# Attention, SoLU MLP and gated MLP on one core: work on w_mid, early weight sums, y sums and y's low parts moved between steps and between GpSimd and VectorE

### What does this kernel compute?

```python
# per batch and head: linear attention with a decayed state
for t in range(S):
    cur = einsum('bhd,bhe->bhde', u * k_t, v_t)
    y[:, :, t] = einsum('bhd,bhde->bhe', r_t, state + cur)
    state = w_t[..., None] * state + einsum('bhd,bhe->bhde', k_t, v_t)
# 3072 tokens, width 384
h = x @ w_in                                   # 384 -> 1024
solu = h * exp(h - max(h)) / sum(exp(h - max(h)))
y = layer_norm(solu) * g_ln @ w_out            # 1024 -> 384 (w_mid in the kernel)
out = (sigmoid(y @ w_gate) * (y @ w_val)) @ w_out2   # 384 -> 1536 -> 384
```

### Which lines change?

Two of the eight w_mid parts are made one step later, on ScalarE and on GpSimd. Of each early weight set, the sums 6, 7 and 14 are finished on VectorE. The first pair's y sums are made three to a step in four steps, where they were four to a step in three, and the low parts that follow come one step later. Some y sums and one wo part move between units, the loads of the next weights move within the last unit of a pair, and at each change of token pair the low parts of operands 0 to 3 are made on VectorE, in the last unit, where GpSimd made them. New semaphores that only count for these are left out below.

```diff
...
@@ -349,10 +353,10 @@
         RESULTS = ((2, 0), (2, 1), (0, 0), (1, 1), (1, 0), (0, 1))
         RAW_Y = {2: (0, 0), 3: (2, 1), 8: (1, 0), 9: (1, 1)}
         SUM_OF_STEP = {14: 0, 4: 1, 6: 2, 13: 3, 5: 4, 7: 5, 0: 6, 1: 7, 10: 8, 11: 9, 12: 10}
-        SUMS_IN_UNIT = ({2: (0, 2), 3: (2, 3), 4: (3, 6), 6: (6, 8), 7: (8, 11)},
+        SUMS_IN_UNIT = ({2: (0, 2), 3: (2, 3), 4: (3, 6), 5: (6, 7), 6: (7, 9), 7: (9, 11)},
                         {2: (0, 2), 3: (2, 5), 4: (5, 7), 5: (7, 9), 6: (9, 11)})
         WO_ORDER = (2, 0, 1, 5, 3, 4, 8, 6, 7, 11, 9, 10)
-        WO_IN_UNIT = {1: (0, 5), 2: (5, 6), 4: (6, 8), 5: (8, 9), 6: (9, 12)}
+        WO_IN_UNIT = {1: (0, 5), 2: (5, 6), 4: (6, 9), 6: (9, 12)}
         WO_FIRST = 7
         RESULT_READ = (6, 7, 10, 11, 12, 13)
         FIRST_Y = 16
@@ -514,10 +518,10 @@
             def change_super(s):
                 U = UNITS * s
                 for p in range(PRODUCTS):
-                    if p in (2, 4, 7):
-                        load_w_part(U, (2, 4, 7).index(p))
-                    if s == 1 and p in (5, 8, 10):
-                        i = SUMS_IN_UNIT[0][UNITS - 1][0] + (5, 8, 10).index(p)
+                    if p in (4, 6, 9):
+                        load_w_part(U, (4, 6, 9).index(p))
+                    if s == 1 and p in (3, 5):
+                        i = SUMS_IN_UNIT[0][UNITS - 1][0] + (3, 5).index(p)
                         store_sums(s, i, i + 1)
                     load_y_op(s, p)
 
@@ -654,18 +658,12 @@
                     add(early_lo_slot(k, 6, 2), raw[:, A02:A10 + 1, :], raw[:, A00:A12 + 1, :], ALU.subtract)
                     add(early_lo_slot(k, 8, 2), raw[:, A20:A22 + 1, :], raw[:, A01:A11 + 1:3, :], ALU.subtract)\
                         .then_inc(early_first_added, 1)
-                    pool.wait_ge(early_first_added, 2 * k + 1)
-                    add(early_lo_slot(k, 6), early_lo_slot(k, 6), raw[:, A20:A20 + 1, :])
-                    add(early_lo_slot(k, 7), early_lo_slot(k, 7), raw[:, A22:A22 + 1, :], ALU.subtract)\
-                        .then_inc(early_added, 1)
                 elif part == 1:
                     add(early_lo_slot(k, 10, 2), twice(A21), raw[:, A22:A11 + 1, :])
-                    add(early_lo_slot(k, 12, 2), twice(A02), raw[:, A11:A10 + 1:2, :])
-                    add(early_lo_slot(k, 14), raw[:, A01:A01 + 1, :], raw[:, A00:A00 + 1, :], ALU.subtract)\
+                    add(early_lo_slot(k, 12, 2), twice(A02), raw[:, A11:A10 + 1:2, :])\
                         .then_inc(early_first_added, 1)
+                else:
                     pool.wait_ge(early_first_added, 2 * k + 2)
-                    add(early_lo_slot(k, 14), early_lo_slot(k, 14), raw[:, A10:A10 + 1, :], ALU.subtract)
-                else:
                     add(early_lo_slot(k, 10, 2), early_lo_slot(k, 10, 2), raw[:, A01:A20 + 1, :], ALU.subtract)
                     add(early_lo_slot(k, 12), early_lo_slot(k, 12), raw[:, A12:A12 + 1, :])\
                         .then_inc(early_added, 1)
@@ -755,8 +753,11 @@
                 if live(m, 1) and not second and not (m == TILES):
                     make_bonus(m, p)
                 k, part = early_unit(m)
-                if k is not None or m >= FIRST_Y:
+                if m == 5 or k is not None or m >= FIRST_Y:
                     pool.wait_ge(ln_ready, 2 * (m - 2))
+                if m == 5:
+                    w_mid_lo_part(KF1 - 2)
+                    w_mid_lo_part(KF1 - 1)
                 if k is not None:
                     if part == 0:
                         add_early(k, 0)
@@ -764,12 +765,12 @@
                     else:
                         early_lo_part(k, 0)
                         early_lo_part(k, 1)
-                elif FIRST_Y <= m < FIRST_Y + 3:
-                    for q in range(3):
-                        sum_first_y(4 * (m - FIRST_Y) + q)
-                elif FIRST_Y + 4 <= m <= TILES:
-                    y_lo_part(3 * (m - FIRST_Y - 4))
-                    y_lo_part(3 * (m - FIRST_Y - 4) + 1)
+                elif FIRST_Y <= m < FIRST_Y + 4:
+                    sum_first_y(3 * (m - FIRST_Y))
+                    sum_first_y(3 * (m - FIRST_Y) + 1)
+                elif FIRST_Y + 5 <= m <= TILES + 1:
+                    y_lo_part(3 * (m - FIRST_Y - 5))
+                    y_lo_part(3 * (m - FIRST_Y - 5) + 1)
                 if live(m, 0):
                     at_least(pool, rk_loaded[p], loads_of(b, m, 16))
                     early = m < B
@@ -801,17 +802,20 @@
                         add_early(k, 2)
                     else:
                         early_lo_part(k, 2)
-                elif FIRST_Y <= m < FIRST_Y + 3:
-                    sum_first_y(4 * (m - FIRST_Y) + 3)
-                elif FIRST_Y + 4 <= m <= TILES:
-                    y_lo_part(3 * (m - FIRST_Y - 4) + 2)
+                elif FIRST_Y <= m < FIRST_Y + 4:
+                    sum_first_y(3 * (m - FIRST_Y) + 2)
+                elif FIRST_Y + 5 <= m <= TILES + 1:
+                    y_lo_part(3 * (m - FIRST_Y - 5) + 2)
                 if live(m, 2):
                     at_least(pool, var_ready, m - 1)
                     nc.gpsimd.tensor_tensor(rstd[:, :], var_eps[:, :], minus_half[:, :],
                                             ALU.pow).then_inc(rstd_ready, 1)
-                if m in (3, 4):
+                if m == 3:
                     for i in range(KF1 // 2):
-                        w_mid_lo_part((m - 3) * (KF1 // 2) + i)
+                        w_mid_lo_part(i)
+                if m == 4:
+                    for i in range(KF1 // 2, KF1 - 2):
+                        w_mid_lo_part(i)
 
             run_steps(step)
             make_bonus(TILES, TILES % 2)
@@ -851,15 +855,11 @@
                     for i in range(*WO_IN_UNIT.get(u, (0, 0))):
                         wo_lo_part(i)
                 if s < SUPERS:
-                    last_sum = s == 1 and u == UNITS - 1
-                    first_sum, end_sum = SUMS_IN_UNIT[s - 1].get(u, (0, 0))
-                    for i in range(first_sum, end_sum - last_sum):
+                    for i in range(*SUMS_IN_UNIT[s - 1].get(u, (0, 0))):
                         pool.wait_ge(product_done, PRODUCTS * U + 1)
                         sum_y(s, i)
                     if u == UNITS - 1:
-                        for p in range(PRODUCTS):
-                            if last_sum and p == 2:
-                                sum_y(s, end_sum - 1)
+                        for p in range(Y_ON_DVE, PRODUCTS):
                             if p in (4, 5, 7):
                                 pool.wait_ge(prod_ready, q + {4: 1, 5: 2, 7: 6}[p])
                             elif p in (11, 12, 13):
@@ -942,6 +942,9 @@
                     k, part = early_unit(n + 1)
                     if k is not None and part == 0:
                         early_hi_part(k, 0)
+                    if n == 4:
+                        w_mid_hi_part(KF1 - 2)
+                        w_mid_hi_part(KF1 - 1)
                     if not late_ln:
                         lnt_hi_part(n, 1)
                 if live(n, 1):
@@ -957,15 +960,18 @@
                     mean_and_square(n)
                 if live(n, 0) and not late_ln:
                     x_hi_part(n)
-                if n in (2, 3):
+                if n == 2:
                     for i in range(KF1 // 2):
-                        w_mid_hi_part((n - 2) * (KF1 // 2) + i)
+                        w_mid_hi_part(i)
+                if n == 3:
+                    for i in range(KF1 // 2, KF1 - 2):
+                        w_mid_hi_part(i)
                 k, part = early_unit(n + 1)
                 if k is not None and part == 0:
                     early_hi_part(k, 1)
                     early_hi_part(k, 2)
-                if FIRST_Y + 2 <= n < TILES - 1:
-                    for p in range(3 * (n - FIRST_Y - 2), 3 * (n - FIRST_Y - 1)):
+                if FIRST_Y + 3 <= n < TILES:
+                    for p in range(3 * (n - FIRST_Y - 3), 3 * (n - FIRST_Y - 2)):
                         y_hi_part(p)
 
             def y_hi_part(p, s=0):
@@ -983,7 +989,9 @@
                         act.wait_ge(w_stored[EARLY[k - 2]], 16)
                     whole = early_raw[k % 2][:, ops, :]
                 else:
-                    act.wait_ge(early_added, 2 * k + q)
+                    act.wait_ge(early_dve_added, k + 1)
+                    if q == 2:
+                        act.wait_ge(early_added, k + 1)
                     whole = early_plain[k % 2][:, ops, 1, :]
                 nc.scalar.copy(early_ops[k % 2][:, ops, 0, :], whole).then_inc(early_hi_made, 1)
 
@@ -1246,6 +1254,24 @@
                 nc.vector.tensor_tensor(x_lo[:, :, :].rearrange("p k t -> p (k t)"), xt_ps[:, 0:DM],
                                         x_hi[:, :, :].bitcast(fp32).rearrange("p k t -> p (k t)"),
                                         ALU.subtract).then_inc(x_lo_ready, 1)
+
```

(45 more changed lines are left out.)

### What does the profiler show before the change?

How to read it: one execution, slowest core, us unless ns; L and a number is a source line. 1 busy time by engine, 2 the same in 40 slices (tenths; PEclk the granted TensorE clock), 3 DMA queues, 4 the chain that set the end, 5 groups by cost and what they waited for, 6 DMA issues and landing times. The chain is left out here.

```text
span 771.3 us, 15513 instructions
## 1 busy us (share of the span) xinstructions
PE 743.7 (96%) x6082; PEld 617.4 (80%) x6082; DVE 592.8 (77%) x914; ACT 315.9 (41%) x590; POOL 370.2 (48%) x362
## 2 busy tenths in 40 slices
PE   7998999999999999999999999899999989999997
PEld 7777888888878888878878887588888768888886
DVE  6898889888878888755768686767868676776864
ACT  2383444444423545445333444534223452432322
POOL 5687888889788567603445546702212360000000
PEclk9999999999999999999999999999999999999999
DMA  8742545855664424342374368456543643542202
GB/s 272 218 150 83 165 148 185 285 184 164 250 218 133 145 83 144 122 157 93 108 308 146 145 218 303 161 225 231 192 151 130 249 161 142 188 161 103 102 1 82
DMA packets 40456, 129.34 MB, mean 168 GB/s; under 512 B 4416, under 2 KB 10176, under 8 KB 39744
## 3 DMA queue, kind: packets, MB, share of 16 engines
q1 hardware_dynamic: 40384, 128.36, 48.0%
HBM read 97.41 MB, written 30.93 MB: 166 GB/s over the span
## 5 line engine op out<-in xcount | busy, mean ns | idle before, releaser
L1513 PE MATMUL product_ps<-y_ops,w_ops 128*128 128x512 f32 x360 | 144.9, 402 | 8.0 <-DVE snaps L1349 3.5
L1514 PE MATMUL product_ps<-y_ops,w_ops 128*128 128x512 f32 x360 | 140.4, 390 | 0.0
L1515 PE MATMUL product_ps<-y_ops,w_ops 128*128 128x512 f32 x360 | 140.3, 390 | 0.0
L1513 PEld LDWEIGHTS product_ps<-y_ops,w_ops 128*128 128x128 f32 x360 | 67.5, 188 | 34.3 <-DVE gates L1349 7.2
L1349 DVE TENSOR_TENSOR snaps<-snaps,product_ps 128x512 f32<-128x512 f32 x96 | 63.4, 684 | 38.1 <-PE product_ps L1515 37.3
L1515 PEld LDWEIGHTS product_ps<-y_ops,w_ops 128*128 128x128 f32 x360 | 67.6, 188 | 14.4
L1028 ACT ACTIVATE gates<-gates 128x512 f32<-128x512 f32 x72 | 45.1, 632 | 78.5 <-DVE gates L1349 78.0
L1514 PEld LDWEIGHTS product_ps<-y_ops,w_ops 128*128 128x128 f32 x360 | 67.6, 188 | 11.5
L1349 DVE TENSOR_TENSOR snaps<-product_ps,snaps 128x512 f32<-128x512 f32 x72 | 49.5, 691 | 35.2 <-PE product_ps L1515 34.3
L602 POOL TENSOR_TENSOR y_ops<-y_ops_plain,y_ops 128x512 fp32r<-128x512 f32 x45 | 60.8, 1373 | 31.3 <-ACT y_ops L976 16.6
L1513 PE MATMUL mlp_ps<-lnt_hi,w_mid_hi 128*128 128x384 f32 x184 | 67.0, 364 | 0.0
(11 more groups left out here) (132 smaller groups left out, 1766.8 us busy)
## 6 DMA issues: line engine op xcount, KB each, us to landing
vrk_sb<-in_vrk SPq DMA_DIRECT2D x24, 672.0 KB, 6.2
w_ops<-w_scratch SPq DMA_DIRECT2D x21, 768.0 KB, 4.7
w_ops<-w_scratch SPq DMA_DIRECT2D x21, 640.0 KB, 7.2
rk_sb<-in_rk SPq DMA_DIRECT2D x24, 448.0 KB, 4.9
w_ops<-w_scratch SPq DMA_DIRECT2D x21, 512.0 KB, 5.7
w_scratch<-early_w_ops SPq DMA_DIRECT2D x5, 1920.0 KB, 8.1
y_sum_scratch<-y_stage SPq DMA_DIRECT2D x22, 256.0 KB, 5.0
y_ops_plain<-y_sum_scratch SPq DMA_DIRECT2D x22, 256.0 KB, 5.2
```

The costliest lines, as they stand in the source:

```text
L1513: nc.tensor.matmul(out_ap, hi, w_hi, start=first, stop=False, skip_group_check=skip_group_check)
L1514: nc.tensor.matmul(out_ap, hi, w_lo, start=False, stop=False, skip_group_check=skip_group_check)
L1515: return nc.tensor.matmul(out_ap, lo, w_hi, start=False, stop=last, skip_group_check=skip_group_check)
```

### How long did it take before?

| what | value |
| --- | --- |
| time, median of 3 runs | 774.88 us (773.9 to 775.98) |
| profiled execution, its own time | 773.04 us |
| span of the profile | 771.3 us |
| PE (TensorE matmul) busy | 743.7 us, 96% |
| DVE (VectorE) busy | 592.8 us, 77% |
| POOL (GpSimd) busy | 370.2 us, 48% |
| ACT (ScalarE) busy | 315.9 us, 41% |

### Faster or slower?

Change in run time: +1.3%.

| | before | after |
| --- | --- | --- |
| time, median of 4 runs | 774.71 us (773.9 to 775.98) | 785.21 us (784.01 to 786.2) |
| profiled span | 771.3 us | 784.1 us |
| first product of the second stage begins at | 338.5 us | 350.7 us |
| first to last product of the second stage | 414.2 us | 414.7 us |

The ratio is 1.0133, 95% interval 1.0112 to 1.0154: the changed kernel is 10.5 us slower. The two spans differ by 12.8 us, and 12.2 us of it is there when the second stage begins.

The account below looks back on a forecast made before the run. TensorE, busy 96% of the span, was taken to bound the kernel, so only its waits could be won. Terms of -2.0, -1.3, -0.7 and +0.5 us summed to -3.5 us, 771.4 us; it predicted 771.6 us, between 768.8 and 775.0 us.

Parts of the forecast that it names:

- slow case: Low parts on VectorE hold back product banks 2 us or more per change, adds delay y_sb 0.5 us in five steps: near 777.5 us.
- The step that failed: First stage, early weights: four adds moved from GpSimd cost VectorE about 0.8 us, before an operation for which it idles 0.67 us.
- the clock only as a gain: Granted clock of 0.57 between 222 and 226 us would go with the wait before it, for another 1.7 us.
- Two of the eight w_mid parts a step later, -2.0 us: First stage: about 2 us of ScalarE work moves to idle time, relieving the chain behind the longest y_sb wait; -2.0 us.
- Relief of GpSimd in the early steps, -1.3 us: Early-weight steps: adds of about 1.8 us leave GpSimd; half of five next-step y_sb waits of about 0.5 us go, -1.3 us.
- Three y sums in a step where there were four, -0.7 us: One y sum fewer per step shortens the 1.82 us wait at 222 us by about 0.7 us; the rest is a late load.
- Low parts of y on VectorE, +0.5 us for both changes of token pair: Token-pair changes: relieves the next unit's start, but costs VectorE 2.7 us among the unit's last results, 1.2 us idle; net +0.5 us.

Follow-up runs that it names:

- nothing moved to VectorE: Changed kernel with the early sums 6, 7, 14 and the low parts of y given back to GpSimd; w_mid, y sums and loads stay moved: 768.9 us, ratio 0.9941.

### Why was the prediction wrong?

The forecast was 771.6 us, 3.1 us faster than before, with a range up to 775.0 us and a chance of 0.09 for a slower kernel; measured were 785.21 us against 774.71 us. Two of its sums do not meet the figures given: its terms lead to 771.4 us, and those of its slow case (twice 2 us, five times 0.5 us, less 2.0 us) to 779.4 us and not 777.5 us.

**The main cause.** Four adds of 128 x 128 on VectorE, which GpSimd had done before, in each of five steps of the first stage, took 3.0 us together, because three of the four lasted until GpSimd's instruction beside them was over. They stand ahead of y_sb, for which TensorE then waited 2.06 to 2.54 us in each of the five steps, 11.4 us in all; behind three more waits than before the granted clock fell, for 1.7 us each. With these adds back on GpSimd and all else kept, the kernel took 769.59 us; with these adds as the only change to the kernel before it took 789.05 us; with GpSimd held until the adds are done it took 771.57 us, and the adds took 0.81 us.

**The step that failed.** The prediction said that the adds "cost VectorE an estimated 0.8 us, ahead of an operation for which it idles 0.67 us anyway". 0.8 us is what they take when GpSimd is held (0.81 us measured); beside GpSimd's multiplications of r, k and vrk they took 3.0 us. The trace of the kernel before had these multiplications at that very place: they ran from 105.32 to 109.83 us, and the adds were to start behind an instruction of VectorE that ended at 105.61 us. In the changed kernel GpSimd begins them up to 1.4 us sooner against VectorE, but they overlap the adds either way. A row that warned of the price was also in use, two paragraphs further on: a subtraction of 0.68 us at the change of token pair that took 1.78 us while GpSimd ran its low parts. The prediction applied it to VectorE's old instructions and not to the new ones. Its slow case named the right place, but at 0.5 us a step where 2.3 us were measured, and it had the clock only as a gain.

The Trainium skill has the rule, in "SBUF — State Buffer", under "Who interferes with whom": "A DVE instruction with two SBUF inputs contends with a GpSimd instruction that reads SBUF". The traces agree: the same add took 1.10 us beside such an instruction and 0.28 us without one. An instruction of VectorE in the same step with one of its two inputs in PSUM kept its time: the subtraction that makes lnt_lo took 0.68 us beside GpSimd's multiplication of r.

**Two of the eight w_mid parts a step later, -2.0 us: right.** VectorE's chain had begun 2.02 us late behind ScalarE's w_mid work, and TensorE waited 2.5 us near 67 us. After the move that wait is absent, in the changed kernel and in the one with the early adds given back; with the adds as the only change it is there (2.46 us). The second stage of the latter begins 4.7 us earlier than that of the kernel before (333.8 against 338.5 us); 2.5 us of it is this wait, and 1.7 us a fall of the granted clock behind a wait at 222 us, which that trace doesn't have.

**Relief of GpSimd in the early steps, -1.3 us: not shown.** The prediction counted on half of five waits of 0.5 us, which TensorE has one step after GpSimd's early adds; in four of the five cases VectorE had waited 0.91 us for GpSimd's vrk_sb. In the changed kernel these waits are gone from these steps, but VectorE came 3.0 us later there and TensorE had just waited longer. With GpSimd held until the adds are done, so that its multiplications end as late as before, both are back (0.91 us, and 0.50 to 0.55 us). No run takes the adds from GpSimd without one or the other.

**Three y sums in a step where there were four, -0.7 us: not there.** The wait for y_sb in that step was 1.82 us before, of which VectorE's wait for the load of wq_sb made 1.02 us. In the other traces it follows the load: 3.31 us with a load wait of 2.71 us in the changed kernel, 1.34 with 0.53 us with the early adds given back, 1.51 with 0.82 us with GpSimd held, and 1.77 with 1.04 us with nothing moved to VectorE. What is left beside the load is 0.80 us before and 0.60 to 0.81 us in these four, and 0.71 us (1.87 with 1.16 us) where the adds are the only change and the y sums are made four to a step, as before. Behind this wait the clock fell in the kernel before and in the changed one, and not in the last three of the four.

**Low parts of y on VectorE, +0.5 us for both changes of token pair: right in sign, too small by one trace of each kernel.** With the early adds given back in both, the second stage takes 414.6 us with the low parts on VectorE and 412.5 us with them on GpSimd, so about +2 us; the times of these two kernels, 769.59 and 768.9 us, have intervals that overlap. The changed kernel's second stage as a whole, which also has moved sums and loads, is 0.5 us longer than before (414.7 against 414.2 us).

### What carries over to other kernels?

Before an elementwise operation with both inputs in SBUF goes to VectorE, look at what GpSimd runs at that moment, in the trace that you have: here three of four adds of 0.28 us lasted until GpSimd's instruction of over 1 us was done. So count the instructions and not only their elements. Taking work from GpSimd also moves its later instructions forward (by up to 1.4 us here), so look at the shifted schedule too. Where the operation must stand there, a wait that holds GpSimd for the short time can be nearly free: here 1.27 to 1.43 us of GpSimd's time in each of the five steps, on an engine that was idle more than half of the span, bought back 13.6 us (785.21 to 771.57 us).

### What did the runs show of the hardware?

Beside a GpSimd instruction of 1.0 to 1.2 us, a VectorE add of two SBUF operands of 128 x 128 took 0.83 to 1.10 us in the changed kernel, and 0.28 or 0.29 us with GpSimd held. In each of the five steps one of the four adds took 0.28 us all the same, as one of GpSimd's instructions gave way to the next.

A wait of TensorE of about 2.3 us was, in the changed kernel, followed by a fall of the granted clock to a mean of 0.57 over 4 us (1.7 us lost) at 142 us, but not at 204 us (2.27 us of waiting, clock 1.00), nor at 82 us (2.54 us); in the kernel with only the early adds moved it followed both a wait of 2.46 us at 67 us, where the kernel before had waited 2.50 us with no fall, and the next one. The levels are 1.2 and 2.4 GHz, and a mean of 0.57 is mostly the lower one. In the kernel before, a fall followed a wait of only 1.82 us. So a wait that grows may cost nearly twice its length, and whether it does was not settled by its length. Nor by the kernel alone: over 23 runs of the kernel before, the mean granted clock went from 0.992 to 1.000, and the times from 779.0 us at 0.992 to 771.76 us at 0.999. A count of falls from one trace is one draw of these.
